# Chunked attention ahead of two expert layers: three buffers for q and k, grouped tail loads, later v loads, and the probabilities scaled on GpSimd

## The diff under test

- q and k (`q_in`, `k_in`) get three buffers instead of two; the waits for their release move from `i - 1` to `i - 2`.
- The tails of q and k are loaded for all four batches of a pair of heads at once, two transfers for q and two for k every four steps, with a semaphore of their own.
- `pair_heads` runs one step ahead, and `load_v` comes one round later on GpSimd.
- The multiplication of the probabilities by the inverse row sum goes from VectorE to GpSimd; the row sums get two buffers; the 1e-9 is added from a constant tile.

```diff
--- before.py
+++ after.py
@@ -123,15 +123,16 @@
 
 
 
-        q_in = [carve(FULL).rearrange("p (c h) -> p c h", h=128) for _ in range(2)]
-        k_in = [carve(FULL).rearrange("p (c h) -> p c h", h=128) for _ in range(2)]
-
-        tail_in = [carve(128) for _ in range(2)]
+        q_in = [carve(FULL).rearrange("p (c h) -> p c h", h=128) for _ in range(3)]
+        k_in = [carve(FULL).rearrange("p (c h) -> p c h", h=128) for _ in range(3)]
+
+        tail_in = [carve(B * 128).rearrange("p (b x) -> p b x", b=B) for _ in range(2)]
 
         turned_sb = [carve(3 * S).rearrange("p (x s) -> p x s", x=3) for _ in range(2)]
         prob = [carve(NPAIR * 128) for _ in range(2)]
         rmax = carve(2 * NPAIR)
-        rsum = carve(2 * NPAIR)
+        rsum = [carve(2 * NPAIR) for _ in range(2)]
+        eps = carve(2 * NPAIR)
         ident = carve(128)
         wg_raw = carve(KD * E).rearrange("p (k e) -> p k e", k=KD)
         v_at = nc.alloc_sbuf_tensor_at("v_at", [128, 2, NCH, 128], fp32, offset=dn_lo_at)
@@ -218,7 +219,8 @@
         gate_hi = sem("gate_hi")
         gate_split = sem("gate_split")
         q_loaded = [sem("q_loaded0"), sem("q_loaded1")]
-        k_loaded = [sem("k_loaded0"), sem("k_loaded1")]
+        k_loaded = [sem(f"k_loaded{x}") for x in range(3)]
+        tail_loaded = [sem("tail_loaded0"), sem("tail_loaded1")]
         q_paired = sem("q_paired")
         v_loaded = [sem("v_loaded0"), sem("v_loaded1")]
         turned = sem("turned")
@@ -332,17 +334,19 @@
                                  ).then_inc(q_loaded[par], 16)
 
             def load_k(i):
-                j, b, par = i // B, i % B, i % 2
-                wait(sp, turned, i - 1)
-                for x, src in enumerate((q, k)):
-                    sp.dma_start(tail_in[par][x * CH:(x + 1) * CH, :].rearrange("p (h d) -> p h d", h=2),
-                                 src[b, 2 * j:2 * j + 2, FULL:S, :].rearrange("h p d -> p h d")
-                                 ).then_inc(k_loaded[par], 16)
-                if i:
-                    for h in range(2):
-                        sp.dma_start(k_in[par][:, :, h * HD:(h + 1) * HD],
-                                     k[b, 2 * j + h, 0:FULL, :].rearrange("(c p) d -> p c d", p=128)
-                                     ).then_inc(k_loaded[par], 16)
+                j, b = i // B, i % B
+                wait(sp, turned, i - 2)
+                for h in range(2):
+                    sp.dma_start(k_in[i % 3][:, :, h * HD:(h + 1) * HD],
+                                 k[b, 2 * j + h, 0:FULL, :].rearrange("(c p) d -> p c d", p=128)
+                                 ).then_inc(k_loaded[i % 3], 16)
+
+            def load_tails(j, x, src):
+                wait(sp, turned, B * (j - 1))
+                for h in range(2):
+                    sp.dma_start(tail_in[j % 2][x * CH:(x + 1) * CH, :, h * HD:(h + 1) * HD],
+                                 src[:, 2 * j + h, FULL:S, :].rearrange("b p d -> p b d")
+                                 ).then_inc(tail_loaded[j % 2], 16)
 
             def load_chunk(s, j, src):
 
@@ -387,11 +391,15 @@
                                      ).then_inc(row_loaded[row], 16)
 
             load_q(0)
+            load_tails(0, 0, q)
             chunks = 0
             for i in range(STEPS):
-                load_k(i)
+                if i:
+                    load_k(i)
                 if i + 1 < STEPS:
                     load_q(i + 1)
+                if i % B in (1, 2) and i // B + 1 < HP:
+                    load_tails(i // B + 1, i % B - 1, (q, k)[i % B - 1])
                 for j in EARLY.get(i, ()):
                     if j >= RING - 2:
                         sp.wait_ge(q_paired, STEPS - RING + j + 1)
@@ -430,9 +438,15 @@
         def _(pool):
             def pair_heads(i):
                 pool.wait_ge(q_loaded[i % 2], 32 * (i // 2 + 1))
-                wait(pool, turned, i - 1)
-                pool.tensor_copy(q_in[i % 2].rearrange("p c (h d) -> p h c d", h=2),
+                wait(pool, turned, i - 2)
+                pool.tensor_copy(q_in[i % 3].rearrange("p c (h d) -> p h c d", h=2),
                                  q_runs[i % 2].rearrange("p h (c d) -> p h c d", c=RUN)).then_inc(q_paired, 1)
+
+            def scale_probs(i):
+                p3 = prob[i % 2].rearrange("p (c s) -> p c s", s=CH)
+                pool.wait_ge(row_sum, 3 * i + 3)
+                pool.tensor_tensor(p3, p3, rsum[i % 2].unsqueeze(2).to_broadcast([128, 2 * NPAIR, CH]),
+                                   ALU.mult).then_inc(prob_ready, 1)
 
             def load_v(i):
                 j, b, par = i // B, i % B, i % 2
@@ -448,18 +462,21 @@
             pool.affine_select(out=ident, in_=ident, compare_op=ALU.not_equal, fill=1.0, base=0,
                                pattern=[[-1, 128]], channel_multiplier=1).then_inc(ident_made, 1)
 
-            for i in range(STEPS + 2):
-                if i == 2:
+            pair_heads(0)
+            for i in range(STEPS + 3):
+                if i == 3:
                     for part in range(2):
                         pool.wait_ge(ident_made, 3 + part)
                         pool.affine_select(out=stack_id[:, :], in_=stack_id[:, :], compare_op=ALU.not_equal,
                                            fill=1.0, base=-part * E, pattern=[[-1, E]],
                                            channel_multiplier=1).then_inc(ident_made, 1)
                     pool.wait_ge(zeroed, 2)
-                if i < STEPS:
-                    pair_heads(i)
-                if i >= 2:
-                    load_v(i - 2)
+                if i >= 3:
+                    scale_probs(i - 3)
+                if i + 1 < STEPS:
+                    pair_heads(i + 1)
+                if i >= 3:
+                    load_v(i - 3)
 
             def load_up(e, i, n):
 
@@ -714,6 +731,9 @@
             for h in range(2):
                 act.dma_start(k_in[0][:, :, h * HD:(h + 1) * HD],
                               k[0, h, 0:FULL, :].rearrange("(c p) d -> p c d", p=128)).then_inc(k_loaded[0], 16)
+            for h in range(2):
+                act.dma_start(tail_in[0][CH:2 * CH, :, h * HD:(h + 1) * HD],
+                              k[:, h, FULL:S, :].rearrange("b p d -> p b d")).then_inc(tail_loaded[0], 16)
             for s in range(STEPS):
                 if s >= 5:
                     store_x_hi(s - 5)
@@ -838,15 +858,12 @@
             def normalise(i):
                 p3 = by_row(prob[i % 2])
                 dve.wait_ge(exped, i + 1)
-                wait(dve, prob_ready, i)
-                nc.vector.tensor_reduce(rsum, p3, AX_X, ALU.add).then_inc(row_sum, 1)
+                wait(dve, prob_ready, i - 1)
+                nc.vector.tensor_reduce(rsum[i % 2], p3, AX_X, ALU.add).then_inc(row_sum, 1)
                 dve.wait_ge(row_sum, 3 * i + 1)
-                nc.vector.tensor_scalar(rsum, rsum, EPS, None, ALU.add).then_inc(row_sum, 1)
+                nc.vector.tensor_tensor(rsum[i % 2], rsum[i % 2], eps, ALU.add).then_inc(row_sum, 1)
                 dve.wait_ge(row_sum, 3 * i + 2)
-                nc.vector.reciprocal(rsum, rsum).then_inc(row_sum, 1)
-                dve.wait_ge(row_sum, 3 * i + 3)
-                nc.vector.tensor_tensor(p3, p3, rsum.unsqueeze(2).to_broadcast([128, 2 * NPAIR, CH]),
-                                        ALU.mult).then_inc(prob_ready, 1)
+                nc.vector.reciprocal(rsum[i % 2], rsum[i % 2]).then_inc(row_sum, 1)
 
             def store_x_lo(i):
                 dve.wait_ge(x_hi, i + 1)
@@ -1098,6 +1115,8 @@
 
             for buffer in v_in:
                 nc.vector.memset(buffer, 0.0).then_inc(zeroed, 1)
+            nc.vector.memset(eps, EPS).then_inc(zeroed, 1)
+            dve.wait_ge(zeroed, 3)
             for s in range(2, STEPS):
                 shift(s - 2)
                 if s >= 5:
@@ -1304,13 +1323,14 @@
                 wait(pe, copied, 2 * s)
                 if s < STEPS:
                     pe.wait_ge(q_paired, s + 1)
-                    pe.wait_ge(k_loaded[s % 2], 64 * (s // 2 + 1))
+                    pe.wait_ge(k_loaded[s % 3], 32 * (s // 3 + 1))
+                    pe.wait_ge(tail_loaded[s // B % 2], 64 * (s // B // 2 + 1))
                     for c in range(RUN):
                         nc.tensor.transpose(T_ps[:, 0, :].rearrange("p (t c) -> p c t", c=RUN)[:, c, :],
-                                            q_in[s % 2][:, c, :], ident)
+                                            q_in[s % 3][:, c, :], ident)
                     for c in range(RUN):
-                        nc.tensor.transpose(T_ps[:, 1, c * 128:(c + 1) * 128], k_in[s % 2][:, c, :], ident)
-                    last = nc.tensor.transpose(TAIL_ps[:, 0:128], tail_in[s % 2], ident)
+                        nc.tensor.transpose(T_ps[:, 1, c * 128:(c + 1) * 128], k_in[s % 3][:, c, :], ident)
+                    last = nc.tensor.transpose(TAIL_ps[:, 0:128], tail_in[s // B % 2][:, s % B, :], ident)
```

## The computation

```python
# q, k, v: batch 4, heads 8, sequence 576, head size 64
def _attn_ref(q, k, v):
    chunk = 64                                   # 9 chunks; each attends to itself only
    scores = scale * np.matmul(q_c, k_c.transpose(0, 1, 2, 4, 3))
    scores = scores - np.max(scores, axis=-1, keepdims=True)
    attn = np.exp(scores)
    attn = attn / (np.sum(attn, axis=-1, keepdims=True) + 1e-09)
    out = np.matmul(attn, v_c)

def _moe_ref(x, w_in, w_out):                    # 2304 tokens, 512 -> 2048 -> 512
    h = x @ w_in
    return (h - np.tanh(h)) @ w_out

def _moe2_ref(x, w_gate, w1, w2):                # 8 experts, 512 -> 1024 -> 512
    P = np.exp(x @ w_gate - max)                 # then 8 rounds of column and row normalisation
    for e in range(8):
        out += P[:, e:e+1] * (np.maximum(x @ w1[e], 0.0) @ w2[e])
```

## Where the time went without the edit

| | before |
|---|---|
| time, median of 3 | 2039.2 us (2036.27 to 2040.94) |
| the profiled execution: time, span | 2036.89 us, 2035.2 us |
| TensorE busy, whole span | 1980.2 us (97%) |
| VectorE / ScalarE / GpSimd busy, whole span | 1107.6 / 765.4 / 543.4 us |
| stretch 50 to 70 us: TensorE / VectorE / ScalarE / GpSimd busy | 12.54 / 12.58 / 8.84 / 6.23 us |
| same stretch: granted TensorE clock, DMA share, traffic | 0.89, 0.51, 128 GB/s |
| scaling of the probabilities on VectorE (L848), 128x640 | 825 ns, once a step |
| copy that pairs the heads on GpSimd (L434), 128x512 | 622 ns, once a step |
| two issues of v on GpSimd (L441) | 1.46 us a step |

### Profiler output for the unedited kernel

One profiled execution on the slowest core, in us unless ns is written; L12 is line 12 of the kernel. 1 busy time (PEld: TensorE's weight loads), 2 busy tenths in 40 slices (PEclk: granted clock), 3 DMA queues, 4 the chain that ended last, 5 costly groups with the idle time before them and its releaser, 6 DMA issues.

```text
span 2035.2 us, 31138 instructions
## 1 busy us (share of the span) xinstructions
PE 1980.2 (97%) x11335; PEld 1824.3 (90%) x11335; DVE 1107.6 (54%) x1766; ACT 765.4 (38%) x1439; POOL 543.4 (27%) x732
## 2 busy tenths in 40 slices
PE   6689999999999999999999999999999999999999
PEld 5589999999889999889998899998899988899988
DVE  6653234345776655455654556555555554565553
ACT  3432132224524443334443334433344433444332
POOL 3300000000333333332333333333323333333330
PEclk9899999999999999999999999999999999999999
DMA  6530002023212222122532122221253221222211
GB/s 157 134 96 1 1 1 73 1 98 120 69 56 73 73 72 72 52 67 67 173 119 64 54 72 72 72 72 54 70 187 97 73 62 58 66 72 72 72 59 45
DMA packets 97014, 150.98 MB, mean 74 GB/s; under 512 B 32688, under 2 KB 52656, under 8 KB 96944
## 3 DMA queue, kind: packets, MB, share of 16 engines
q1 hardware_dynamic: 76944, 94.68, 15.4%
q0 software_dynamic: 18944, 55.07, 8.2%
q10 hardware_dynamic: 1056, 0.26, 0.1%
HBM read 134.23 MB, written 15.73 MB: 74 GB/s over the span
## 4 chain that ended last, share of the span: by engine, by line
PE 91%; DVE 3%; issue 2%; DMA 1%; ACT 1%; POOL 1%; SPq 0%; POOLq 0%; DVEq 0%; ACTq 0%
PE ps L1555 12%; PE ps L1557 12%; PE ps L1553 12%; PE ps L1492 11%; PE ps L1493 11%; PE ps L1494 11%; PE ps L1349 6%; PE ps L1350 6%; PE ps L1351 6%; DMA up_raw<-in_moe_w 1%; PE ps L1343 1%; PE ps L1309 1%; PE ps L1330 0%; PE ps L1312 0%; PE ps L1319 0%
## 5 line engine op out<-in xcount | busy, mean ns | idle before, releaser
L1557 PE MATMUL ps<-dn_hi,h_lo 128*128 128x512 f32 x1152 | 449.5, 390 | 0.0
L1555 PE MATMUL ps<-dn_lo,h_hi 128*128 128x512 f32 x1152 | 449.3, 390 | 0.0
L1553 PE MATMUL ps<-dn_hi,h_hi 128*128 128x512 f32 x1152 | 448.6, 389 | 0.0
L470 POOL DMA_DIRECT2D up_raw<-in_moe_w x288 | 208.9, 729 | 684.1 <-DVE up_lo L988 236.4
L1492 PE MATMUL ps<-X_hi,up_hi 128*128 128x384 f32 x768 | 258.7, 337 | 2.5 <-ACT sum_a L671 1.0
L1494 PE MATMUL ps<-X_hi,up_lo 128*128 128x384 f32 x768 | 257.9, 336 | 0.0
L1493 PE MATMUL ps<-X_lo,up_hi 128*128 128x384 f32 x768 | 257.7, 336 | 0.0
L1557 PEld LDWEIGHTS ps<-dn_hi,h_lo 128*128 128x128 f32 x1152 | 216.2, 188 | 45.2
L1555 PEld LDWEIGHTS ps<-dn_lo,h_hi 128*128 128x128 f32 x1152 | 216.2, 188 | 43.1
L1553 PEld LDWEIGHTS ps<-dn_hi,h_hi 128*128 128x128 f32 x1152 | 216.3, 188 | 43.0
L1062 DVE SCALAR_TENSOR_TENSOR acc<-ps,P,acc 128x512 f32<-128x512 f32 x126 | 94.6, 750 | 270.1 <-PE ps L1557 270.0
(11 more groups left out here) (153 smaller groups left out, 3506.8 us busy)
## 6 DMA issues: line engine op xcount, KB each, us to landing
dn_raw<-in_moe_w SPq DMA_DIRECT2D x192, 256.0 KB, 2.7
up_raw<-in_moe_w POOLq DMA_DIRECT2D x96, 256.0 KB, 3.1
up_raw<-in_moe_w POOLq DMA_DIRECT2D x192, 128.0 KB, 2.9
xs<-X_hi SPq DMA_DIRECT2D x28, 192.0 KB, 2.2
xs<-X_lo SPq DMA_DIRECT2D x28, 192.0 KB, 2.5
v_at<-in_v POOLq DMA_DIRECT2D x32, 144.0 KB, 3.4
X_hi<-xs SPq DMA_DIRECT2D x6, 768.0 KB, 4.2
X_lo<-xs SPq DMA_DIRECT2D x6, 768.0 KB, 5.7
```

Source lines behind the costliest of these rows:

```text
L470: pool.dma_start(up_raw[:, at * 256:at * 256 + width].rearrange("p (k f) -> p k f", f=128), w1_v[ds(e, 1), :, kt, f * 128:(f + 1) * 128].r ...
L1553: nc.tensor.matmul(dst, hh[:, f, cols], dn_hi[:, f, :], start=f == 0, stop=False, skip_group_check=True)
L1555: nc.tensor.matmul(dst, hh[:, f, cols], dn_lo[:, f, :], start=False, stop=False, skip_group_check=True)
L1557: last = nc.tensor.matmul(dst, hl[:, f, cols], dn_hi[:, f, :], start=False, stop=f == KF - 1, skip_group_check=True)
```

## Forecast, written ahead of the run

With the k and tail loads out of the attention loop, TensorE's own sequence was to remain, 4.7 us a step at mixed clocks instead of 6.1: 15 x 1.4 = 21 us less, giving 2018 us, range 2008 to 2031.

## On the chip

The kernel now needs 1.3% less time.

The changed kernel takes 2012.06 us (median of 4 runs, 2010.44 to 2015.88) against 2039.28 us before (4 runs, 2036.27 to 2040.94). The ratio is 0.9871, with a 95% interval of 0.9853 to 0.9889. The two profiled executions took 2036.89 and 2012.51 us, so 24.4 us of the difference can be followed in their traces; the other 3 us lie inside the scatter of the runs.

A forecast was written before the change was run, and what follows sets the result against it.

The forecast's parts named there:

- GpSimd's load of 4.0 us a step: Attention step: scaling 1.9 us estimated, pairing copy 0.62 and v issues 1.46, about 4.0 us on GpSimd.
- mixed clocks: Attention steps after the change: TensorE's sequence partly at fast, partly at slow clock, expected 4.7 us a step.
- the two sequences that it names: TensorE, first transpose to end of attend matmuls: 3.66 us at the fast clock, 5.06 us at the slow one.
- fifteen savings of 1.4 us: The 15 steps between first and last turn, 6.1 to 4.7 us each: 15 x 1.4 = 21 us less.
- pessimistic case: Attention stage: if VectorE, GpSimd and the transfers hold each other up, perhaps half of the saving is left.
- The case against the change: GpSimd's broadcast multiply takes twice the estimate: step about 6.5 us, kernel near 2045 us; slower was given 0.06.
- almost two steps of slack: Attention stage: the scaled probabilities have this much slack, so the longer scaling on GpSimd stays hidden.

## Afterwards

### Why the prediction came out as it did

The forecast was 2018 us with a range of 2008 to 2031, and the kernel took 2012 us. The size was near; the reason given for it was wrong. That the size was near all the same is luck: the change also moved the loads of v, to which the forecast gave no effect, and that move took out the very gap that the forecast had counted.

**The cause of the gap.** The prediction said that each turn (the transposes of q and k) idled 2.49 us because the k and tail transfers, with two buffers, were issued late, and that the third buffer and the grouped tails would remove it. That step failed. The kernel before with only these two parts of the change took 2038.4 us, ratio 1.000 (0.999 to 1.001), and kept a gap of 2.49 us. The transfers that SyncE issued right after one turn (at 57.47 to 58.77 us, after the turn at 55.72) belonged to the turn two steps on, at 69.42. The cause was the order on GpSimd. There the loads of v waited for the attend matmuls of the same step (end 59.38), took 1.46 us to issue (59.69 to 61.14), and only behind them came the copy that pairs the heads of q (61.14 to 61.76), which the turn at 61.87 needs. Moving the loads of v one round later, and nothing else, took the kernel before to 2014.4 us, 23.6 of the 27.2 us. Putting them one round earlier in the changed kernel, with every buffer and tail load left as changed, took it to 2044.1 us; there they held up the scaling of the probabilities, which had moved to GpSimd, and no longer the pairing, which ran a step ahead. This is the main cause, shown in both directions: the loads of v, waiting for attend, stood on GpSimd ahead of work that the next step needed. What the pairing one step ahead would bring alone was not run.

The trace gives "issue" as what ended the gap, a label that names nobody; the last transfer issued before the gap was then taken for the one that was awaited, without asking for which step it was. The Trainium skill (Perfetto Trace Analysis, Identifying Dependency Chains) says that an instruction waiting on several engines may have separate semaphore instructions with further conditions put before it. The turn waits for the copies of the previous one, the paired q, and k and the tails, and the row shows only "issue", which fits. The three waits have to be taken from the code, and each producer's end looked up: the copy on GpSimd ended 0.1 us before the turn in each of the eleven gaps between 28 and 97 us. The row of GpSimd's own wait pointed there too; this is the view of waits of the kernel before, from 28 to 97 us (columns: total us, times, longest):
```profile
POOL v_at L441 <- PE ps L1343: 47.8, 10, 5.6
PE ps L1309 <- issue: 27.3, 11, 2.5
```
GpSimd waits for attend once a step and TensorE stands 2.5 us once a step: each waits for the other in turn, and they close a loop.

**An issue is work.** The prediction counted the 1.46 us of the v issues in GpSimd's load of 4.0 us a step, and that load was no limit (3.4 us were measured: 1.26 for the scaling, 0.61 for the pairing, 1.50 for the issues); what counted in the kernel before was their place in the order of GpSimd's work, where they held the next step up. The Trainium skill (Perfetto Trace Analysis, DMA Instruction — SWDGE (GPSIMD)) describes a DMA instruction on GpSimd as the generation of descriptors by its processors, and its end in the profile as the end of that, not of the transfer. The trace agrees: a pair of issues took 1.46 us on GpSimd, the copy started at their end, and the data landed a median of 3.4 us after an issue.

**The size of a step.** The prediction took 6.1 us a step, a mean over all 15 intervals, with the first four of 3.5 to 4.7 us in it, in which attend does not run yet. The last ten took 6.86 us: 3.66 us of TensorE's sequence at full clock, 2.49 us of gap, and 1.40 us more in every other step, at half clock, 0.70 on the mean. After the change they took 4.35 us. It was forecast that mixed clocks would stay and give 4.7; the mean of the two sequences that it names (3.66 and 5.06) is 4.36, and it does not say what the other 0.3 us are. They did not stay mixed: without the gap the granted clock is 1.00 from 30 to 70 us, where it had been 0.86 to 0.89 from 30 to 90. So a step lost 2.49 us of gap and 0.70 us of slow clock, and took on about 0.7 us of a new wait (4.35 less 3.62 to 3.66). That makes 25.1 us over ten steps. The first five intervals are 3.4 us shorter together and the first turn is 1.2 us later, so the last turn comes 27.3 us earlier; 2.7 us of this are given back between it and the dense layer's second product. The forecast of 21 us was thus made of fifteen savings of 1.4 us, where the traces show ten of 2.5 and 2.2 us in what lies before them: the saving of a step was sized too small, and more steps counted in part made up for it.

The Trainium skill (TensorE: Matmul & The Clock Gate, HAM oscillation) describes a matmul loop that waits between its groups, falls to half clock in the wait and starts each group slow. The trace of before agrees in part: after gaps of 2.49 us the clock was at 1.2 GHz (four transposes in 1.08 us) and at 2.4 GHz (0.63 us) in alternate steps; after the change every turn from the fifth on ran at 2.4 GHz (0.65 to 0.66 us).

**The new limit.** The prediction gave the transfers 0.7 of busy time and a minor part in a pessimistic case. They are full: a share of 1.05 from 50 to 70 us. (The 0.51 of before, taken up by the ratio of the steps, 6.86 to 4.35 us, would be 0.80, an estimate.) The turns come 3.6 to 5.3 us apart, those of more than 4.5 us with a wait of 0.8 to 1.6 us before attend. The profile writes ScalarE's copy of the turned tiles beside that wait (1.23 us before the attend at 38.80 in the changed kernel), but by the code attend needs only the copies of the turn before, and the attend at 33.88 did begin before that same copy of its step had ended (34.37 to 34.69). Of attend's other waits the low part of the previous result was stored by 36.63; what is left is v, whose transfers for 38.80 were issued at 31.61; this step of the account is read from the code and no row names it. With 128 of 864 KB a step not loaded, the steps fell to a mean of 3.76 us, most of them 3.62, and the median landing of v from 4.8 to 3.8 us. So the arrival of the loads costs about 0.6 us a step in the changed kernel, shown on the step. In the whole time it isn't: 2009.2 against 2012.1 us, with intervals that overlap.

**The scaling on GpSimd.** It was priced at 1.9 us, scaled up from 750 ns for 256 columns, and took 1.256 us. The case against the change, a GpSimd loop of 6.5 us from a multiply twice as long as estimated, did not come. That the scaling would stay off the path held in the steady steps, but not with almost two steps of slack: before the last ten turns' transposes of the probabilities the scaled tiles were ready 0.6 to 2.1 us ahead, less than half a step, and behind the last turn the transposes at 75.11 us waited 1.41 us for them. The Trainium skill (GPSIMD Engine Reference, Elementwise) gives 4497 ns for 2048 columns of a two-input operation; by it 640 columns would be 1.4 us, an estimate, and the trace's 1.256 us is somewhat below. What the move is worth: with the scaling back on VectorE the steps take 4.53 us, every one set by VectorE, against 4.35, and the kernel 2014.7 against 2012.1 us. The intervals overlap, so only the difference of 0.18 us a step is shown, about 2 us over ten steps.

**What the buffers are worth** in the changed kernel was not measured by itself. On the kernel before the third buffer of k and the grouped tails give nothing; in the kernel with only the v loads moved, seven turns waited for k, 5.7 us in all and 2.8 us at most, the longest in the turn at 18.41, before the steps are steady; the third buffer may remove them, which is not shown.

### What to carry to other kernels

GpSimd issued its transfers in program order here, so everything behind the issues of v waited for what they waited for (up to 5.6 us for attend) and for the 1.46 us of issuing as well. Put the work that the next step needs ahead of loads that wait for this step; here an edit of three lines that moved the v loads one round later brought most of the gain, and the extra buffers alone nothing. When a gap's releaser is "issue", list the waits of the instruction from the code and see which producer ended last, and for which step each transfer is, before naming a cause. A step time for a forecast is taken from the steady steps, and a removed gap can give back its clock as well as its length, here 0.70 us a step on top of 2.49.

### What the runs showed of the hardware that was not expected

- GpSimd's multiply with a broadcast operand took 1.256 us for 640 columns, where another two-input operation takes 0.750 us for 256. If both follow one line, that is 1.3 ns a column and 0.4 us fixed, an estimate from two points of different operations; scaling by the column count alone overprices the large one.
- Gaps of 2.49 us between bursts of 3.7 to 5.1 us left TensorE at the slow clock in every other step, so that intervals of 6.15 and about 7.55 us (7.51 to 7.65) alternate over ten steps.
- In the changed kernel, transfers in short runs fill the DMA engines (a share of 1.05) at 212 GB/s: of the 32,687 packets of the first 90 us 31,584 are under 2 KB. There a cut of 15% in bytes took the median landing from 4.8 to 3.8 us.
